# One fused attention and mixing kernel: who turns the spatial weights, who scales the probabilities, and when the token copies are split

**Profile.** How to read it: one execution, slowest core, us unless ns; L and a number is a source line. 1 busy time by engine, 2 the same in 40 slices (tenths; PEclk the granted TensorE clock), 3 DMA queues, 4 the chain that set the end, 5 groups by cost and what they waited for, 6 DMA issues and landing times.

```text
span 561.7 us, 7624 instructions
## 1 busy us (share of the span) xinstructions
PE 525.1 (93%) x2692; PEld 412.0 (73%) x2692; DVE 284.1 (51%) x797; ACT 173.7 (31%) x429; POOL 112.0 (20%) x136
## 2 busy tenths in 40 slices
PE   6799999999999999843999999999999999999996
PEld 5466666677777788632888888888888888888885
DVE  5879988877575368615622264614146424011112
ACT  4765666555554343203321011021111102011010
POOL 5833411100000002995049800000000000000000
PEclk9899999999999999885999999999999999999999
DMA  7979545551641122566013200002000002000002
GB/s 170 221 188 177 113 110 105 131 115 44 128 139 29 30 38 38 120 146 147 1 34 117 76 0 2 0 0 76 1 1 1 0 2 75 1 0 1 0 1 79
DMA packets 73739, 37.30 MB, mean 66 GB/s; under 512 B 58208, under 2 KB 68448, under 8 KB 73696
## 3 DMA queue, kind: packets, MB, share of 16 engines
q1 hardware_dynamic: 49776, 20.49, 17.1%
q0 software_dynamic: 3168, 11.54, 6.9%
q10 hardware_dynamic: 20752, 4.73, 4.2%
HBM read 32.54 MB, written 3.15 MB: 64 GB/s over the span
## 4 chain that ended last, share of the span: by engine, by line
PE 77%; DVE 8%; SPq 8%; issue 3%; DMA 2%; ACT 1%; ACTq 1%; POOL 0%; DVEq 0%
PE ps L1386 64%; SPq L460 7%; PE ps L1359 4%; PE ps L1403 4%; PE ps L1430 3%; DVE sc L1002 2%; DVE pr L1018 1%; PE ps L1531 1%; DMA qk_first<-in_k 1%; ACTq L637 1%; DVE q_turned L949 1%; PE ps L1363 1%; DVE small L1076 1%; DVE k_turned L949 0%; SPq L387 0%
## 5 line engine op out<-in xcount | busy, mean ns | idle before, releaser
L1307 DVE SCALAR_TENSOR_TENSOR hT_lo<-ps,hT_hi 128x512 fp32r<-128x512 f32 x48 | 33.2, 692 | 167.5 <-ACT hT_hi L868 167.5
L868 ACT ACTIVATE hT_hi<-ps 128x512 fp32r<-128x512 f32 x48 | 28.7, 598 | 223.2 <-PE ps L1386 223.2
L653 ACT ACTIVATE pr<-sc,small 128x256 f32<-128x256 f32 (+1 forms) x96 | 46.2, 483 | 46.6 <-DVE small L1002 46.4
L1002 DVE CUSTOM_DVE_ANT_0 sc<-ps,bias 128x256 f32<-128x256 f32 (+1 forms) x96 | 35.0, 398 | 14.4 <-PE ps L1403 12.2
L1386 PE MATMUL ps<-win_hi,xT_hi 128*128 128x512 f32 x96 | 39.8, 414 | 0.0
L1166 DVE STREAM_TRANSPOSE ys<-tokens 32x128 f32<-32x128 f32 x128 | 38.7, 302 | 1.8
L1386 PE MATMUL ps<-win_hi,xT_lo 128*128 128x512 f32 x96 | 37.7, 393 | 0.0
L1386 PE MATMUL ps<-win_lo,xT_hi 128*128 128x512 f32 x96 | 37.5, 391 | 0.0
L1386 PE MATMUL ps<-uT_hi,w1a_hi 128*128 128x512 f32 x96 | 37.5, 390 | 0.0
L1386 PE MATMUL ps<-uT_hi,w1a_lo 128*128 128x512 f32 x96 | 37.4, 389 | 0.0
L1386 PE MATMUL ps<-w2a_hi,hT_hi 128*128 128x512 f32 x96 | 37.3, 389 | 0.0
(11 more groups left out here) (165 smaller groups left out, 1083.1 us busy)
## 6 DMA issues: line engine op xcount, KB each, us to landing
w_raw<-in_moe_w_ch POOLq DMA_DIRECT2D x16, 512.0 KB, 4.3
vn<-in_v SPq DMA_DIRECT2D x12, 256.0 KB, 3.5
out<-ys SPq DMA_DIRECT2D x12, 256.0 KB, 2.2
qk_late<-in_q SPq DMA_DIRECT2D x24, 112.0 KB, 3.7
qk_late<-in_k SPq DMA_DIRECT2D x24, 112.0 KB, 3.8
wsp<-in_moe_w_spatial ACTq DMA_DIRECT2D x6, 384.0 KB, 4.4
vp<-in_v SPq DMA_DIRECT2D x10, 224.0 KB, 4.3
w_raw<-in_moe_w_in POOLq DMA_DIRECT2D x4, 512.0 KB, 5.1
```

Source lines behind the costliest of these rows:

```text
L653: act.activation(pr[:, k % 3, e, 0:w], sc[:, k % 2, e, 0:w], ACT.Exp, bias=nmax[:, k % 2, e:e + 1], scale=-1.0, accum_out=sums[:, k % 3, e ...
L868: act.activation(hT[0][:, n % 2, :], h1_ps(n), ACT.Relu).then_inc(s["hT_hi"], 1)
L1002: dve.tensor_tensor_reduce(out=sc[:, k % 2, e, 0:w], in0=scores_ps(k, e)[:, 0:w], in1=bias[:, 2 * p + e, WINDOW - w:WINDOW], scale=-SCALE, ...
L1307: dve.scalar_tensor_tensor(hT[1][:, n % 2, :], h1_ps(n), 0.0, hT[0][:, n % 2, :], ALU.max, ALU.subtract).then_inc(s["hT_lo"], 1)
```

**Starting point.**

- median of 3 runs: 565.22 us (563.82 to 565.73)
- profiled execution, its own time: 563.56 us
- span of its trace: 561.7 us
- TensorE busy (matmuls): 525.1 us, 93%
- VectorE busy: 284.1 us, 51%
- ScalarE busy: 173.7 us, 31%
- GpSimd busy: 112.0 us, 20%

**Computes.**

```python
def attention(q, k, v, n_global, n_local):
    scores = q @ k.transpose(0, 1, 3, 2) / sqrt(D)
    keep = is_global | is_local            # key < n_global, or 0 <= query - key < n_local
    scores = where(keep, scores - slope[head] * dist, -1e9)
    a = exp(scores - max(scores)); a = a / (sum(a) + 1e-9)
    return a @ v

def gated(x, w_in, w_spatial, b_spatial, w_out):       # x: 2 x 768 x 512
    h = maximum(x @ w_in, 0)                           # w_in: 512 x 1024
    u, v = h[..., :512], h[..., 512:]
    v_n = (v - mean(v)) / sqrt(var(v) + 1e-6)
    v_s = einsum('ts,bsd->btd', w_spatial, v_n) + b_spatial[None, :, None]
    return (u * v_s) @ w_out

def mixed(x, U, V, w_ch1, w_ch2):                      # rank 32, w_ch1: 512 x 2048
    u = x + (x.transpose(0, 2, 1) @ U @ V).transpose(0, 2, 1)
    return u + maximum(u @ w_ch1, 0) @ w_ch2
```

**Change tried.** First, in the first batch too, the `w_spatial` rows are now loaded in blocks, by GpSimd's queue (`load_rows`), and turned by VectorE (`turn_wsp(0, t)`); TensorE's 36 transposes of `wsp` and their loads on ScalarE's queue are gone, and both splits read the turned copy in SBUF. Second, `halves` makes ScalarE scale the second head's probabilities in units 30 to 47 as in units 0 to 8. Third, in the second batch `uT_hi` and `uT_lo` of the four token tiles stand together at tile `NT - 2`, `turn_rows` stands one tile earlier (the last one behind `gv_lo`), block loads on ScalarE's queue stand behind `gT_hi`, and the blocks of the second batch's tile 0 come by GpSimd's queue. Fourth, one half product (`HELD`: the second half of `u` of the last tile) is issued behind the first tile's `mix_tokens`. Left out of the diff: the branch `every()`, which these inputs do not take, and lists of semaphores.

```diff
 ALONE = LAG + NT * NP
+HELD = B - 1, NT - 1, 3
...
         def wsp_blocks(t):
             return (wsp_late if t % 2 else wsp)[:, :].rearrange("p (a k c) -> p a k c", a=TURNS, c=TURN)
+        def turned_wsp(b, t):
+            return wsp_turned[t % 2 if b else 0]
         def wspT_of(b, t):
...
+        def halves(k):
+            return k + 1 if k < SHARED else SHARED + k + 1 - ALONE if ALONE <= k <= LAST else 0
         def wait(e, name, n):
...
                 part = slice(n * S // PIECES, (n + 1) * S // PIECES)
                 pool.tensor_tensor(v_st[low, part], v4_raw[low, part], v_st[low, part],
                                    ALU.subtract).then_inc(s["v4_split"], 1)
+            def load_rows(b, t):
+                pool.wait_ge(s["wsp_turned"], b * (2 * NT) + 2 * t)
+                for y in range(TURNS):
+                    pool.dma_start(wsp_blocks(0)[y * TURN:(y + 1) * TURN, :, :, :].rearrange("p a k c -> p (a k) c"),
+                                   blocks_d[t, y, :, :, :]).then_inc(s["blocks_first" if b else "rows_loaded"], 16)
             def deviation(m):
...
                 if n >= ready["in"] - 1:
                     deviation(n - ready["in"] + 1)
             split_u((0, 1))
+            load_rows(0, 0)
             deviation(3)
             split_u((3,))
             split_u_low()
...
                     split_v(2 * (m - 4) + n)
             pool.wait_ge(s["u_split"], 4)
             pool.wait_ge(s["v4_split"], PIECES)
+            for t in range(1, NT):
+                load_rows(0, t)
+            load_rows(1, 0)
             wait(pool, "qk_turned", TILES)
             for n in (ready["out"], ready["out"] + 1):
                 load_chunk(n)
...
             def v4_hi():
                 act.wait_ge(s["v4_loaded"], 16 * (P // RANK))
                 act.activation(v_st[:, :], v4_raw, ACT.Copy).then_inc(s["v4_hi"], 1)
-            def load_wsp(t):
-                act.dma_start(wsp[:, :], wsp_d[t, :, :]).then_inc(s["wsp_loaded"], 16)
             def load_blocks(t):
                 if t < NT:
...
             def wsp_hi(b, t, h, wide):
                 half = slice(h * HALF, (h + 1) * HALF)
-                if b:
-                    act.wait_ge(s["wsp_turned"], 2 * t + h + 1)
-                    src = wsp_turned[t % 2][:, half, :].rearrange("p k n -> p (k n)")
-                else:
-                    wait(act, "wsp_transposed", 2 * t + h + 1)
-                    src = wsp_ps(h, wide)
-                act.activation(wspT_of(b, t)[0][:, half, :].rearrange("p k n -> p (k n)"), src,
+                act.wait_ge(s["wsp_turned"], b * (2 * NT) + 2 * t + h + 1)
+                act.activation(wspT_of(b, t)[0][:, half, :].rearrange("p k n -> p (k n)"),
+                               turned_wsp(b, t)[:, half, :].rearrange("p k n -> p (k n)"),
                                ACT.Copy).then_inc(s["wspT_hi"], 1)
             def gT_hi(b, t):
...
                             wsp_hi(b, t + 2, h, True)
                         if b == 0 and t + 1 < NT:
                             wsp_hi(b, t + 1, h, True)
-                    if b:
-                        load_blocks(t + 4)
-                    elif t + 2 < NT:
-                        load_wsp(t + 2)
                     if t:
                         x2_hi(b, t - 1, True)
                     gT_hi(b, t)
-                    if b and t < TB:
-                        uT_hi(0, t)
+                    if b:
+                        load_blocks(t + 4)
+                    if b and t == NT - 2:
+                        for j in range(TB):
+                            uT_hi(0, j)
             def every():
                 late_heads()
...
                     if t >= 1 and q == 1:
                         gv_hi(0, t - 1)
                     exps(k + 2)
-                    if k + 1 < SHARED:
+                    if halves(k + 1):
                         normal_half(k + 1)
                     if t >= 0 and q == 2:
                         v_relu(0, t, False)
...
                     probs_out(k)
                     if k == 17:
                         v4_hi()
-                    if k == 8:
-                        load_wsp(0)
-                load_wsp(1)
                 u_relu(0, NT - 1, False)
                 gv_hi(0, NT - 1)
                 for t in range(NT):
...
                     if t:
                         x2_hi(0, t - 1, False)
                     exps(a + 2)
+                    normal_half(a + 1)
                     probs_out(a)
                     gT_hi(0, t)
                     exps(a + 3)
+                    normal_half(a + 2)
                     probs_out(a + 1)
+                    exps(a + 4)
+                    if a + 3 <= LAST:
+                        normal_half(a + 3)
                     if t + 1 < NT:
-                        wsp_hi(0, t + 1, 0, False)
-                    exps(a + 4)
-                    if t + 1 < NT:
-                        wsp_hi(0, t + 1, 1, False)
-                    if t + 2 < NT:
-                        load_wsp(t + 2)
-                    elif t + 2 == NT:
-                        load_blocks(0)
+                        for h in range(2):
+                            wsp_hi(0, t + 1, h, False)
                     if a + 2 <= LAST:
                         probs_out(a + 2)
                 x_hi(TILES - 1)
...
                 dve.reciprocal(inverse[:, k % 3, :], eps_sums).then_inc(s["inverse_ready"], 1)
                 dve.wait_ge(s["inverse_ready"], k + 1)
                 w = width(k // NP % NT)
-                for e in range(1 if k < SHARED else 2):
+                for e in range(1 if halves(k) else 2):
                     ins = dve.tensor_scalar(pr[:, k % 3, e, 0:w], pr[:, k % 3, e, 0:w],
                                             inverse[:, k % 3, e:e + 1], None, ALU.mult)
                 ins.then_inc(s["normal"], 1)
...
                     gv_lo(b, t - 1)
                 normed(b, t)
-            def turn_wsp(t):
-                dve.wait_ge(s[f"blocks_loaded{t % 2}"], 16 * TURNS * (t // 2 + 1))
-                if t % 2 == 0:
-                    dve.wait_ge(s["mixed"], NT + max(t - 1, 0))
-                elif t > 1:
-                    dve.wait_ge(s["mixed"], NT + t - 1)
+            def turn_wsp(b, t):
+                if b == 0:
+                    dve.wait_ge(s["rows_loaded"], 16 * TURNS * (t + 1))
+                    dve.wait_ge(s["mixed"], t)
+                else:
+                    if t:
+                        dve.wait_ge(s[f"blocks_loaded{t % 2}"], 16 * TURNS * ((t + 1) // 2))
+                    else:
+                        dve.wait_ge(s["blocks_first"], 16 * TURNS)
+                    if t % 2 == 0:
+                        dve.wait_ge(s["mixed"], NT + max(t - 1, 0))
+                    elif t > 1:
+                        dve.wait_ge(s["mixed"], NT + t - 1)
                 for h in range(2):
                     half = slice(h * HALF, (h + 1) * HALF)
-                    dve.transpose(wsp_turned[t % 2][:, half, :].rearrange("p k (r a) -> p a k r", a=TURNS),
-                                  wsp_blocks(t)[:, :, half, :]).then_inc(s["wsp_turned"], 1)
+                    dve.transpose(turned_wsp(b, t)[:, half, :].rearrange("p k (r a) -> p a k r", a=TURNS),
+                                  wsp_blocks(t if b else 0)[:, :, half, :]).then_inc(s["wsp_turned"], 1)
             def wsp_lo(b, t, h, wide):
                 dve.wait_ge(s["wspT_hi"], b * (2 * NT) + 2 * t + h + 1)
                 half = slice(h * HALF, (h + 1) * HALF)
                 hi, lo = [w[:, half, :].rearrange("p k n -> p (k n)") for w in wspT_of(b, t)]
-                src = wsp_turned[t % 2][:, half, :].rearrange("p k n -> p (k n)") if b else wsp_ps(h, wide)
-                dve.tensor_tensor(lo, src, hi, ALU.subtract).then_inc(s["wspT_lo"], 1)
+                dve.tensor_tensor(lo, turned_wsp(b, t)[:, half, :].rearrange("p k n -> p (k n)"), hi,
+                                  ALU.subtract).then_inc(s["wspT_lo"], 1)
             def gate(b, t, wide):
                 m = b * NT + t
...
                 for t in range(NT):
                     gate(b, t, True)
                     if b and t + 2 < NT:
-                        turn_wsp(t + 2)
+                        turn_wsp(1, t + 2)
                     if b == 0 and t + 1 < NT:
+                        turn_wsp(0, t + 1)
                         for h in range(2):
                             wsp_lo(b, t + 1, h, True)
-                    if b and 0 < t <= TB:
-                        uT_lo(0, t - 1)
                     if t:
                         x2_lo(b, t - 1, True)
                     gT_lo(b, t)
+                    if b and t == NT - 2:
+                        for j in range(TB):
+                            uT_lo(0, j)
                     for h in range(2):
                         if b and t + 2 < NT:
                             wsp_lo(b, t + 2, h, True)
...
                         if t == 3:
```

(83 more changed lines are left out.)

1 line of the change is left out of this document (removed).

**Estimate beforehand.** TensorE was taken to bound nearly the whole kernel, except a 17 us standstill in the second batch. Terms 17.2 + 1.7 + 1 + 2 = 22 us took 565.2 to about 543.5 us, range 538 to 551.

**After the run.** Change in run time: -4.1%.

The kernel after takes 541.84 us (median of 4 runs, 540.08 to 544.26), the kernel before 565.48 us beside it (563.82 to 566.55): a ratio of 0.9587, 95% interval 0.9537 to 0.9638. The profiled execution took 543.24 us, its span is 541.4 us.

What follows compares the result with a forecast made beforehand.

Steps and rivals of the forecast that it cites:

- The hole: Second batch's mixing, 245 to 262 us: TensorE's 17 us standstill vanishes once token splits move to the fifth tile, about -17.2 us.
- the low clock: In the 4 us behind the standstill, TensorE's clock, 0.58 of full before, should not fall: about -1.7 us.
- The copies land near 251.5 us: Second batch: token block copies, begun one projected tile earlier, land near 251.5 us; TensorE reaches their splits near 260 us.
- The held half product: Second batch: it covers part of the wait for the last normalised tile and the gate before that, estimated -1 us.
- First batch, 5 us shed and 3 given back: First batch: TensorE sheds 36 transposes, some 5 us; 2 to 3 us go in new waits, net -2 us.
- The new wait: First batch: VectorE's turn, scaling, high and low part must end before the next tile's products; 2 to 3 us lost.
- The strongest way to the other side: GpSimd's row-block issue makes TensorE wait 4 us or more per first-batch tile, hole only moved: about 570 us; slower 0.04.

Runs made afterwards that it cites:

- first batch's part alone: The kernel after with the second batch's order put back (splits, block loads, turn_rows, last half product): 562.02 us against 566.32 of before, ratio 0.9918.

**Why the prediction was right.**

It forecast 543.5 us (538 to 551) by a sum of four terms, and 541.84 us was measured. The main cause of the outcome is the one named: ScalarE, which runs its instructions in order, no longer stands at the splits of token tiles whose 64 copies have not landed. Moving only these splits to the fifth tile took the kernel from 566.3 to 548.9 us, three quarters of the whole gain of 23.6 us.

That the sum came within 2 us is in part luck, for two errors cancel. The hole and the low clock were put at 18.9 us, and moving the splits alone gave 17.5. The first batch was put at 2 us, and its part alone gave 4.3 (562.0 against 566.3 us). By difference 1.8 us are left for what was put at 1.

**The hole, TensorE's standstill in the second batch, vanishes, -17.2 us, and the low clock behind it, -1.7 us.** Right. TensorE was busy for 0.00 of 17.00 us in before, and for all of the 28 us from 238 to 266 us in after, at a granted clock of 1.00 (the 2.4 GHz level) where before had 0.58 in the 4 us behind its idle stretch. With the splits alone the second batch's products (the stretch called mixing here) fell from 102.05 to 85.10 us, 17.0 us, where the two terms make 18.9; with the whole change they took 81.18.

**The copies land near 251.5 us, TensorE gets there near 260.** Right: the last copy is issued at 249.2 us, at a median of 2.5 us to landing, and ScalarE takes the first tile at 261.1 us. The earlier start of the copies was not needed for that: with the start of before they were issued by 256.3 us, still ahead of their use at 267.9. By itself the earlier start gave 2.1 us (564.2 against 566.3 us; 3.0 by the ratio), since most of the hole stays: TensorE waited 13.5 us instead of 17.2.

**The held half product, -1 us, for part of the wait for the last normalised tile and for the gate before that.** Half right. The 0.9 us for the last normalised tile has another cause: it went when only the copies were started earlier, since the last of VectorE's block turns for them then stands behind the low part that TensorE waits for, and it stayed away with the half product put back. The wait of 0.84 us for the first gate came back with the half product put back and is in no trace that holds it. The times don't settle it: put back, the kernel took 542.1 us, within the spread of after. The prediction missed its price: GpSimd's first weight chunk waits for that half product and starts at 229.2 us, with it put back at 223.7, so that in one trace of after GpSimd's instructions lay beside VectorE's four token splits, which took 6.36 us instead of 2.49 and held TensorE for 1.7 us at the last gate.

**First batch, 5 us shed and 3 given back: -2 us.** Too small, and made up of the wrong parts. With the first batch's part alone the kernel took 562.0 us against 566.3, 4.3 us less. The first batch's products with the last attention units (the loop) took 75.6 us in its trace, where three traces with the loop of before took 78.8 to 81.1. The new wait was there, in the fifth tile: TensorE stood 1.5 us for the low part of the weights, and the clock fell behind it in one of five traces (18 products in 5.96 us instead of 4.37). Moving the 36 transposes to VectorE is worth little: the whole change without that, and without ScalarE's scaling, took 541.9 us against 540.2, with intervals that overlap. What the prediction did not see is that before had a hidden cost in the same place: ScalarE issued four block loads for 2.6 us while `pT` and `xT` waited for it, and TensorE then stood 1.5 us for a gate and 0.4 us for `xT_lo`. Those loads on GpSimd's queue alone took the kernel from 566.0 to 563.7 us, about half of what the term came to. The diff had the line, and the chain of before had it too. ScalarE's scaling of half the probabilities, counted as relief for VectorE, showed nothing: 541.35 us without it.

**The strongest way to the other side, GpSimd's issue of the row blocks.** It did not come: GpSimd's 28 row and block DMAs took it 0.72 us each (the median), and TensorE waited for no row DMA. The margin is thin in one place only: with the turn put directly behind the gate VectorE waited 1.91 us for the rows in the first tile.

That the fifth tile's wait came from the query tile's turn ahead of the weights' turn was my first reading, and it fell: with the two exchanged the wait stayed at 1.5 us and the kernel at 541.1 us. With the weights' turn behind the gate, their high part ahead of ScalarE's exponentials and their low part ahead of the next turn, the wait was gone; so it is set by VectorE's work between the gate's low part and the weights', and by ScalarE's order, though which of the three moves did it was not separated. That kernel took 541.0 us: in the first tile VectorE waited for the rows, and TensorE 1.9 us for scores. With the turn behind the gate from the second tile on, `wsp_hi` ahead of the exponentials, and the token splits spread over two tiles, the kernel took 538.44 us against 540.21 us of after on the same chip. Its loop was 1.1 us shorter. That its mixing was 1.5 us shorter too is not shown to be due to the spread: the spread alone gained nothing (542.24 us), a trace with the mixing order of after took 80.35 us against 80.23 here, and the lengths of VectorE's subtractions change with how they fall beside GpSimd's work.

**What to carry to other kernels.**

When an engine that runs in order has to take work that comes from a long chain of DMAs, put that work where the data will have landed, not where the first piece could be taken; here this was worth 17 us, and starting the DMAs earlier only 2 to 3. Read a diff for what it takes off a queue as well as for what it computes elsewhere: four DMA issues in front of a copy cost 2.3 us, no less than what moving 36 transposes from TensorE to VectorE gave back (1.7 us, not clear of the noise). Before work is moved to another engine, sum all that this engine does between the last input and the first use, with what stands ahead of each step in the other engines' order; exchanging two neighbours in that sum changed nothing here.

Before a small difference is read from two traces, take more traces of the same code: the loop of before took 78.8, 80.6 and 81.1 us in three, so one pair of traces gave 1.6 us for a part that was worth 4.

**What the runs showed of the hardware that was not expected.**

VectorE's subtraction of two SBUF tiles is held up by GpSimd's instructions. `uT_lo` (128 x 512) takes 683 to 687 ns while GpSimd is idle and up to 2882 ns in after beside GpSimd's work on 128 x 1024 chunks, where a subtraction took 2.4 us or more and a cast 1.05 us; `wspT_lo` with both inputs in SBUF ranged from 514 to 2751 ns. Four `uT_lo` in a row took 6.36 us beside GpSimd and 2.49 us without. The Trainium skill ("SBUF — State Buffer", section "SBUF: two separate sides") says that VectorE with two SBUF inputs and a GpSimd instruction that reads SBUF share one pair of ports, taken by one of them for a whole instruction. The trace agrees with that: three `uT_lo` in a row ended 0.54 to 0.56 us behind the end of a GpSimd subtraction, a cast and a subtraction. A subtraction with one input in PSUM was not held: `gT_lo` took 0.68 us beside the same GpSimd subtraction. The change moves the weights' source from PSUM to SBUF in the first batch, but there nothing came of it, since GpSimd splits no weights in that stretch: the twelve `wspT_lo` took 540 to 577 ns, in before 532 to 559.

TensorE's clock does not follow a short wait in the same way each time. Behind the same 1.54 us wait in the fifth tile it fell to 0.72 of full over 164 to 170 us in one trace of after, with 0.50 (the 1.2 GHz level) from 165 to 167 us, and stayed at 1.00 in four other traces with the same code there. In the loop of before TensorE waits 1.5 us for a gate and 0.4 to 1.1 us for `xT_lo` near its end; the clock stayed at 1.00 in one trace and fell to 0.77 over 180 to 185 us and to 0.66 over 185 to 190 us in two others. Traces of one code therefore differ by 1.6 to 2.3 us in that stage, and a gain of that size needs the time of many runs.
